# Fetching the first expert's second-layer weights after the attention instead of during it

**Profile.** The page is one execution under the profiler, slowest core; times in us unless marked ns, Lnnn a source line. Parts: engine busy times, 40 slices in busy tenths (PEclk is TensorE's granted clock), DMA queues, the critical chain, the costliest instruction groups (busy, mean ns, idle before and its releaser), DMA issues.

```text
span 768.4 us, 14782 instructions
## 1 busy us (share of the span) xinstructions
PE 753.6 (98%) x5399; PEld 704.9 (92%) x5399; DVE 485.5 (63%) x924; ACT 278.6 (36%) x506; POOL 89.6 (12%) x121
## 2 busy tenths in 40 slices
PE   8989999999999999999999999999999999999996
PEld 6878889999999999999899999999999999999994
DVE  5678888677576676666567777547654555553371
ACT  4445563465564555442133333211321221222021
POOL 2000064201100110100011100301110030111003
PEclk9999999999999999999999999999999999999998
DMA  9989856398788788698742777885544475545302
GB/s 173 225 208 252 212 182 226 93 356 273 256 299 296 230 300 283 217 368 296 288 135 72 273 262 282 292 301 192 173 170 170 172 275 218 187 156 189 153 1 82
DMA packets 116633, 168.81 MB, mean 220 GB/s; under 512 B 63982, under 2 KB 83475, under 8 KB 116563
## 3 DMA queue, kind: packets, MB, share of 16 engines
q1 hardware_dynamic: 111149, 156.90, 60.9%
q0 software_dynamic: 4176, 10.92, 4.4%
q10 hardware_dynamic: 1238, 0.08, 0.1%
HBM read 131.34 MB, written 36.54 MB: 218 GB/s over the span
## 4 chain that ended last, share of the span: by engine, by line
PE 87%; SPq 5%; DVE 4%; issue 1%; DMA 1%; ACT 1%; POOLq 0%; POOL 0%; DVEq 0%; ACTq 0%
PE pz L2205 34%; PE po L2230 19%; PE py L2142 14%; PE pu L2131 9%; SPq L598 3%; PE pu L2113 3%; PE pu L2121 2%; DMA k_in<-in_k_dram 1%; PE pscore L1857 1%; PE pout L1927 1%; PE px L2094 1%; PE pq L1880 1%; SPq L594 1%; PE pk L1880 1%; PE pstate_bank L1913 0%
## 5 line engine op out<-in xcount | busy, mean ns | idle before, releaser
L2205 PE MATMUL pz<-x_hi,w_hi 128*128 128x384 f32 x504 | 170.7, 339 | 0.3 <-DVE u L1716 0.3
L2205 PE MATMUL pz<-x_hi,w_lo 128*128 128x384 f32 x504 | 170.1, 338 | 0.0
L2205 PE MATMUL pz<-x_lo,w_hi 128*128 128x384 f32 x504 | 169.9, 337 | 0.0
L1716 DVE TENSOR_TENSOR u<-pz,p 128x384 f32<-128x384 f32 x72 | 40.2, 558 | 116.2 <-PE pz L2205 116.2
L2205 PEld LDWEIGHTS pz<-x_hi,w_hi 128*128 128x128 f32 x504 | 94.5, 188 | 3.7 <-DVE u L1716 0.6
L2205 PEld LDWEIGHTS pz<-x_lo,w_hi 128*128 128x128 f32 x504 | 94.8, 188 | 0.8
L2205 PEld LDWEIGHTS pz<-x_hi,w_lo 128*128 128x128 f32 x504 | 94.7, 188 | 0.1
L1142 ACT COPY p<-pz 128x384 f32<-128x384 f32 x36 | 17.3, 480 | 213.7 <-PE pz L2205 213.7
L2230 PE MATMUL po<-wo_hi,g_lo 128*128 128x512 f32 x216 | 84.2, 390 | 0.0
L2230 PE MATMUL po<-wo_hi,g_hi 128*128 128x512 f32 x216 | 84.2, 390 | 0.0
L2230 PE MATMUL po<-wo_lo,g_hi 128*128 128x512 f32 x216 | 84.2, 390 | 0.0
(11 more groups left out here) (267 smaller groups left out, 1339.2 us busy)
## 6 DMA issues: line engine op xcount, KB each, us to landing
land<-in_moe_w_dram SPq DMA_DIRECT2D x64, 512.0 KB, 7.6
w_hi<-bilinear_weights SPq DMA_DIRECT2D x31, 896.0 KB, 4.7
w_lo<-bilinear_weights SPq DMA_DIRECT2D x31, 896.0 KB, 7.0
bilinear_weights<-w_hi SPq DMA_DIRECT2D x12, 896.0 KB, 10.1
bilinear_weights<-w_lo SPq DMA_DIRECT2D x12, 896.0 KB, 11.2
wo_land<-in_moe_w_out_dram SPq DMA_DIRECT2D x18, 512.0 KB, 3.9
q_in<-in_q_dram SPq DMA_DIRECT2D x32, 128.0 KB, 3.4
k_in<-in_k_dram SPq DMA_DIRECT2D x32, 128.0 KB, 3.5
```

Source lines behind the costliest of these rows:

```text
L1716: nc.vector.tensor_tensor(dst, pz[n % 2][:, 0:T], more, ALU.add).then_inc(z_kept_dve, 1)
L2205: ins = nc.tensor.matmul(pz[n % 2][:, 0:T], w, m, start=(k in FRESH and j == 0 and i == 0), stop=(j == DH2 - 1 and i == 2), skip_group_che ...
```

**Old kernel.**

- median of 3 runs: 767.03 us (766.03 to 768.75)
- profiled execution: 770.35 us, of which the page's span is 768.4 us
- PE busy: 753.6 us, 98%
- DVE busy: 485.5 us, 63%
- ACT busy: 278.6 us, 36%
- granted clock of TensorE, mean: 0.997
- chain that ended last: PE 87%, SPq 5%, DVE 4%, issue 1%, DMA 1%, ACT 1%
- land<-in_moe_w_dram: 64 transfers of 512.0 KB, median 7.6 us to landing

**Computes.**

```python
def _attn_ref(q, k, v):                       # q, k, v: (4, 8, 576, 64) f32
    B, H, S, D_ = q.shape
    scale = 1.0 / np.sqrt(D_)
    scores = scale * np.matmul(q, k.transpose(0, 1, 3, 2))
    gamma = 1.0 - 2.0 ** (-5.0 - np.arange(H, dtype=np.float32))
    pos = np.arange(S)
    rel = pos[:, None] - pos[None, :]
    Dmat = np.where(rel >= 0, gamma[:, None, None] ** rel[None, :, :], 0.0)
    return np.matmul(scores * Dmat[None, :, :, :], v)

def _moe_ref(x, w_gate, w_output_gate, w1, w2):   # w1: (8, 512, 1024), w2: (8, 1024, 512)
    logits = x @ w_gate
    e_idx = np.argmax(logits, axis=1)
    ...                                       # gate_w: the softmax probability of e_idx
    eom = 1.0 / (1.0 + np.exp(-(x @ w_output_gate)))
    for e in range(E):
        mask = e_idx == e
        h = np.maximum(x[mask] @ w1[e], 0.0)
        ye = h @ w2[e]
        out[mask] = gate_w[mask, None] * eom[mask, e, None] * ye
    return out

def _moe2_ref(x, w_a, w_b, w_out):            # w_a, w_b: (512, 1536), w_out: (1536, 512)
    return (x @ w_a) * (x @ w_b) @ w_out

def reference(...):
    attn_out = _attn_ref(q, k, v)
    x = attn_out.transpose(0, 2, 1, 3).reshape(B * S, H * D)    # (2304, 512)
    return _moe2_ref(_moe_ref(x, ...), ...)
```

**Change tried.** Only the w1 units are now fetched and split during the attention. The four w2 units are fetched with the loads that the later experts use, once the early gather has landed (x_first), ahead of the last batch's last two stores of x. ScalarE rounds units 4 and 5 before it turns the first window out and 6 and 7 after that. VectorE subtracts all four in the first expert pass. TensorE begins with the w1 units split, and waits for one w2 unit at every second step of the first expert's down product.

```diff
--- before.py
+++ after.py
@@ -429,7 +429,7 @@
         gates_in = sem("gates_in")
         gates_squared = sem("gates_squared")
 
-        first_in = [sem("first_up_in"), sem("first_down_in")]
+        first_in = sem("first_up_in")
         unit_in = [sem(f"unit_in{u}") for u in range(UE)]
         hi_done = sem("hi_done")
         lo_done = sem("lo_done")
@@ -509,8 +509,8 @@
             if first:
                 return None
             if last:
-                return {1: (2, 4), 2: (3, 5), 3: (6, 6)}.get(c)
-            return {1: (b - 1, b * 2 - 2), 3: (b + (DC - 1), b * 2 - 1)}.get(c)
+                return {1: (2, 2), 2: (3, 3)}.get(c)
+            return {1: (b - 1, b - 1)}.get(c)
 
         def expert_windows(eng, e, b0, body):
 
@@ -604,17 +604,11 @@
 
 
 
-            def load_first(kind, i):
-
-                sp.wait_ge(first_in[kind], i * 16 + 16)
+            def load_first(i):
+
+                sp.wait_ge(first_in, i * 16 + 16)
                 sp.sem_inc(alone_sp, 1)
-                if kind == 0:
-                    src = w1.rearrange("e (d p) f -> p (e d) f", p=P)[:, bass.ds(i, 1), :]
-                    dst = land[0][:, bass.ds(i, 1), :]
-                else:
-                    src = w2.rearrange("e (g two p) n -> p (e g) two n", p=P, two=2)[:, bass.ds(i, 1), :, :]
-                    dst = land[0][:, bass.ds(i + DC, 1), :].rearrange("p u (g n) -> p u g n", g=2)
-                sp.dma_start(dst, src).then_inc(first_in[kind], 16)
+                sp.dma_start(land[0][:, bass.ds(i, 1), :], w1.rearrange("e (d p) f -> p (e d) f", p=P)[:, bass.ds(i, 1), :]).then_inc(first_in, 16)
 
 
             load_tile(0, 0, from_q_k_v[0:2])
@@ -631,11 +625,10 @@
                     store_tile(b, c)
                     sp.wait_ge(mixed, b * C + (c + 1))
                     load_tile(b + 1, c)
-                    if c >= C - 2:
-                        load_first(c - (C - 2), b)
-            for kind in range(2):
-                load_first(kind, B - 1)
-            for c in range(C):
+                    if c == C - 2:
+                        load_first(b)
+            load_first(B - 1)
+            for c in range(TOGETHER):
                 store_tile(B - 1, c)
 
             def load_unit(e, s, u):
@@ -649,6 +642,12 @@
                     src = w2.rearrange("e (g p) n -> p (e g) n", p=P)[:, bass.ds(e * (F // P) + g0, 2), :]
                     dst = dst.rearrange("p (g n) -> p g n", g=2)
                 sp.dma_start(dst, src).then_inc(unit_in[u], 16)
+
+            sp.wait_ge(x_first, 16 * WB)
+            for u in range(DC, UE):
+                load_unit(0, 0, u)
+            for c in range(TOGETHER, C):
+                store_tile(B - 1, c)
 
             def load_x2(pair):
 
@@ -1016,17 +1015,23 @@
                     if unit:
                         u = unit[0]
                         if last:
-                            act.wait_ge(first_in[u // DC], 16 * (u % DC) + 32)
+                            act.wait_ge(first_in, 16 * u + 32)
                         else:
-                            act.wait_ge(first_in[c // 3], b * 16 + 16)
+                            act.wait_ge(first_in, b * 16 + 16)
                         act.sem_inc(alone_act, 1)
                         nc.scalar.copy(w_hi[0][:, bass.ds(u, 1), :], land[0][:, bass.ds(u, 1), :]).then_inc(hi_done, 1)
 
             batches(act, batch)
             keep_x(B - 1, C - 1)
             round_x(C - 1)
-            act.wait_ge(first_in[1], 16 * DC + 16)
-            nc.scalar.copy(w_hi[0][:, UE - 1, :], land[0][:, UE - 1, :]).then_inc(hi_done, 1)
+
+            def first_high(u):
+
+                act.wait_ge(unit_in[u], 16)
+                nc.scalar.copy(w_hi[0][:, u, :], land[0][:, u, :]).then_inc(hi_done, 1)
+
+            for u in range(DC, DC + 2):
+                first_high(u)
 
 
             def turn_window(b, d, src):
@@ -1035,6 +1040,8 @@
 
             for d in range(DC):
                 turn_window(0, d, py[d])
+            for u in range(DC + 2, UE):
+                first_high(u)
 
             act.wait_ge(starts_ready, 1)
 
@@ -1053,7 +1060,7 @@
 
                 def high(u):
                     if first:
-                        act.wait_ge(unit_in[u], e * 16 + 16)
+                        act.wait_ge(unit_in[u], e * 16 + (16 if u < DC else 32))
                         nc.scalar.copy(w_hi[1 - s][:, u, :], land[1 - s][:, u, :]).then_inc(hi_done, 1)
 
                 def relu(f):
@@ -1217,8 +1224,7 @@
             dve.sem_inc(y_kept[1], 2)
             dve.sem_inc(y_stored, 16)
             dve.sem_inc(ids_stored, 16)
-            dve.sem_inc(first_in[0], 16)
-            dve.sem_inc(first_in[1], 16)
+            dve.sem_inc(first_in, 16)
             dve.sem_inc(h_lo_ready, NPU)
             dve.sem_inc(stage_stored, 32)
 
@@ -1616,18 +1622,20 @@
                 for f in range(NPU):
                     rest(f)
                     if first and e == 0 and f == 1:
-                        first_low(UE - 2, UE - 2)
+                        first_low(DC, DC)
                 if first and e == 0:
                     keep_slots()
+                    first_low(DC + 1, DC + 1)
                 if first and e > 0:
                     stage_combine(e - 1)
                     stage_low(e - 1, 0)
                 for f in range(NPU, NPU + 2):
                     rest(f)
                     if first and e == 0 and f == NPU:
-                        first_low(UE - 1, UE - 1)
+                        first_low(UE - 2, UE - 2)
                 if first and e == 0:
                     make_gates()
+                    first_low(UE - 1, UE - 1)
                 if first and e > 0:
                     stage_low(e - 1, 1)
                 low(0)
@@ -2095,7 +2103,7 @@
                 last.then_inc(xb_turned, 1)
 
 
-            pe.wait_ge(lo_done, UE - 2)
+            pe.wait_ge(lo_done, DC)
 
             def body(e, s, b):
 
@@ -2161,8 +2169,11 @@
                         turn_slots()
                 pe.wait_ge(y_kept[0], b * 2 + 2)
                 pe.wait_ge(y_kept[1], b * 2 + 2)
-                weights(UE)
+                if e > 0:
+                    weights(UE)
                 for f in range(FF):
+                    if e == 0 and f % 2 == 0:
+                        weights(DC + f // 2 + 1)
                     down(f)
                     if f >= 2 and f < 2 + DC:
                         if f == 2 and e == 0:
```

**Outcome.** About level: a run takes 0.17% less time than it did.

With the change the kernel takes 766.16 us (median of 21 runs, 764.71 to 767.90) against 767.07 us before (21 runs, 765.84 to 769.87). The ratio of the times is 0.9983, with a 95% interval of 0.9975 to 0.9990: 1.3 us faster, 0.8 to 1.9 us, where the medians themselves differ by 0.91 us. A later comparison of the same two kernels on one chip gave 765.60 against 766.85 us, ratio 0.9978 (0.9966 to 0.9990). The profiled execution took 765.67 us, with a span of 763.7 us. That is 4.7 us less than the span before, far more than the medians differ, so one pair of profiles can't be read as the gain.

What follows compares the result with a forecast made beforehand. The prediction took the attention loop as held partly by SyncE's queue and copies ahead of TensorE's next tile, its end by a VectorE chain. 2.9 less 0.1 gave 2.8 us: 767.0 to 764.2 us, range 762.0 to 767.0.

Steps and rivals of the forecast that it cites:

- a loop that gives back 2.9 us: Attention loop: waits of 3.2 us go with the moved fetch and copies; some become other waits, so 2.9 us counted.
- a first expert pass that costs 0.1 us: First expert pass: VectorE does four subtractions for two, 2.4 us more, mostly covered by slack; 0.1 us taken as cost.
- faster by over 0.3%: Whole kernel: outcome given chance 0.65, against 0.28 for within 0.3% and 0.07 for slower.
- the issue of the fetch: SyncE's queue in the attention loop: issuing the second fetch takes 0.42 us of the chain, which the change removes.
- the 512 KB in front of k: Attention loop, wait of 4.99 us for k_in: the fetch's 512 KB add perhaps 1 us, which the change removes.
- ScalarE's copy: Attention loop: the copy to w_hi after 56 us, 0.66 us on the chain, goes with the change.
- the fourth term: Attention loop: ScalarE's copy to w_hi after 80 us, 1.08 us on the chain, goes with the change.
- the attention's end costs nothing: Attention's end: four fetches need about 6 us, ScalarE copies 1.05 us more, but x_lo waits for VectorE's chain; cost zero.
- The tenths of margin: Second window's turning in the first expert pass: only some tenths of margin left for VectorE's extra subtractions; 0.1 us allowed.
- The way to a slower kernel: Second window's turning: late units or crowded VectorE stall TensorE 2.4 us or more, loop returns 1 us: 768.6 us; slower 0.07.

**Why the prediction was right in direction and too large in size.**

The forecast was 764.2 us, 2.8 us less than before, from a loop that gives back 2.9 us and a first expert pass that costs 0.1 us. Measured were 766.16 us against 767.07, a ratio of 0.9983 (0.9975 to 0.9990), so about 1.3 us: inside the range, and the likelier outcome by the chances given (faster by over 0.3%) did not come.

**The main cause of the gain is the boundary between the second and third batch of the attention, where the next k landed late and a copy of ScalarE stood behind it.** There TensorE stood between its last score of one batch and its first of the next for 6.11, 5.58 and 5.68 us in three profiles of the kernel before, and for 3.84 and 3.83 us in two with the change: 1.95 us by the means (5.79 less 3.84). Two things stood in one row. The next batch's k lands late, VectorE waits for it at the head of its queue with the previous tile's logits behind, and ScalarE copies x, state, xT, one second-layer unit and only then q.

The fetch made k late. From SyncE's issue of the last v ahead of the fetch to the landing of that k it is 9.18 to 9.44 us in the five profiles with the fetch there and 7.64 to 8.12 us in the three without, 1.4 us less by the means; the kernel before with that fetch alone left out has 8.12 us. The copy came on top. In the five profiles with ScalarE's copy in the row the first score follows the start of k's scaling by 5.95 to 5.96 us, and in the one without it in which k still lands late by 5.36 us: the copy is worth 0.59 us. With only VectorE's subtractions moved it stayed at 5.96 us and the kernel's time didn't move (ratio 1.0005, 0.9992 to 1.0018), so nothing points to the subtractions, though that interval would still hide 0.6 us.

The boundary alone flatters each part. It took 4.74 us with the fetch left out, 3.97 us with only the splitting moved and the fetch kept, and 5.24 us with only the subtractions moved, but it also shrinks when TensorE is held up earlier. With only the splitting moved the second batch itself took 25.54 us, where two profiles of the kernel before have 24.43 us. From the first batch's last score to the third's first, which takes in both, it is 30.01 and 30.11 us in those two (32.15 us in the first, long one), 29.93 us with only the fetch left out, 29.51 us with only the splitting moved, 29.66 us with only the subtractions moved, and 29.28 and 28.71 us with the change. So up to there the change gains 1.1 us against the later two profiles (1.8 us against all three). By their timed runs the kernels with the fetch or the splitting changed alone can't be told from the kernel before (ratios 0.9988 and 0.9992, both intervals reaching 1.0), so the share of each part rests on the traces.

The Trainium skill, "TensorE: Matmul & The Clock Gate", section "Architectural detail: the array is 16× 32×32, not 1× 128×128", calls the queues of ScalarE and VectorE strict first-in, first-out, while TensorE can pull weight loads ahead. The trace agrees: nothing of VectorE's logits or ScalarE's qT passed what stood before it, while TensorE stood idle for the q.

**Right: the fetch and the copy at that boundary, one by one.** I had counted 0.42 us for the issue of the fetch and some 1 us for the 512 KB in front of k, 1.42 us where 1.4 us were measured, and 0.66 us for ScalarE's copy, where 0.59 us were measured. Within the fetch two misses cancel, which is luck: it holds SyncE's queue for 0.7 us (2.02 to 2.07 us from that v to the next store with it, 1.31 us without), and the k behind it takes 4.89 us to land in place of 4.30 us, 0.6 us more.

**Too much: their sum, 2.08 us.** TensorE's own work between the two scores is 3.83 us. In the two profiles of the kernel before in which the second batch ran undisturbed the boundary took 5.58 and 5.68 us, so 1.75 to 1.85 us were to be had. That the means give 1.95 us, so near to 2.08, is partly the luck of the one long profile with 6.11 us.

**Wrong: the fourth term, 1.08 us for ScalarE's copy at the boundary of the third and fourth batch.** The row stood on the chain with its full length, so I added it in full, and took only 0.3 us off the whole sum of 3.2 us for other waits. But there k is not late, and TensorE has 3.82 us of its own work between the two scores. Before it took 4.09 to 4.10 us. The copy cost 0.28 us, in every profile that has it, and without it TensorE itself is the chain. With 1.8 and 0.28 the loop can give back 2.1 us, not 2.9, and stalls inside the second batch took 0.4 and 1.0 us of that in the two profiles with the change.

**Right: the attention's end costs nothing.** From the fourth batch's last score to the first h_lo of the expert pass, where VectorE releases TensorE's up products, it is 19.22 us before and 19.21 us after, though 2 MB are fetched there (251 GB/s for 90 GB/s between 106 and 116 us) and ScalarE has one copy more. Before and after, the chain of waits from 118 us to that h_lo is VectorE's own small steps alone.

**Right, with 0.1 us too much: the first expert pass.** VectorE does four subtractions of 1.21 us for two, and the pass takes 24.52 us for 24.54. The tenths of margin that I feared for at the second window's turning weren't spent: VectorE still waits 1.6 us in all there for ScalarE, after 2.2 us before. The way to a slower kernel that I had named, a stall of TensorE at that turning, didn't come; the 768.6 us that I gave for it is 0.2 us above its own terms, 767.0 and 2.4 less 1.0.

**Why the timed gain is smaller than 2.3 us.** From the second batch's last score to the expert pass the change saves 2.3 us in the profiles (71.98 us by the mean of three before, 69.67 us after), but the timed runs give 1.3 and 1.7 us in two comparisons (upper ends of the intervals 1.9 and 2.6 us). That milestone leaves out the second batch. From the first batch's last score to the first h_lo of the expert pass it is 96.34 and 96.22 us in the later two profiles of the kernel before and 95.10 and 94.55 us with the change: 1.45 us, in line with the timed runs. The first profile of the kernel before has 98.27 us. Its execution took 770.35 us, longer than any of the 21 timed runs (at most 769.87 us), and only one of 29 later runs was as long (770.77 us), so it isn't typical. It loses 1.6 us inside the second batch and 1.1 us behind the h_lo: from there to the last product it has 634.78 us, the other two have 633.66 and 633.61 us, and the changed kernel 633.37 and 633.61 us.

The second batch of the changed kernel took 25.44 and 24.88 us, 1.0 and 0.4 us over the undisturbed 24.43 us. These stalls have their causes ahead of what the change moves. In the first profile TensorE's larger gaps are at 28.25 and 37.50 us; in the second one it waits at 44.30 us for ScalarE, which stood waiting for a first-layer unit that both kernels fetch, issued at 36.04 us and 6.38 us on its way. The first fetch that the change moves is issued at 42.59 us or later in the kernel before. **Open:** how often such stalls come in either kernel, which two or three profiles can't tell, and with it how much of the 2.1 us a typical execution keeps.

**What to carry to other kernels.**

A row's length on the chain of waits is an upper bound of what taking it away gives. A tighter one is the distance between two milestones less the busiest engine's own work between them: here a 1.08 us row was worth 0.28. Where a late transfer, an in-order engine and a copy stand in one row, they add until another engine's work becomes the floor, so try the parts apart before you credit one of them. Put the first milestone ahead of any stall, as a wait that shrinks may only have moved to an earlier place: the boundary with only the splitting moved was 1.7 us shorter than in the two later profiles of the kernel before, the stretch with the second batch in it 0.5 us. And compare milestones over several profiles before you trust the difference of two spans: this pair said 4.7 us where the timed runs said 1.3.

**What the runs showed of the hardware.**

I hadn't expected the 5.95 us from the start of k's scaling to the next batch's first score to repeat within 0.01 us in five profiles of three kernels, while the second batch's last score moved by 1.8 us from profile to profile. The engines' part is rigid here; what varies is when transfers land and how long TensorE is held up on the way. The 2 MB of the moved fetches, four transfers of 512 KB issued at 105.44 us with two stores of x right behind them at 107.43 us, ran at 410 GB/s in their best slices, as the DMA answer after for 100 to 122 us shows (the 447 GB/s near its end belong to later fetches):

```profile
GB/s 220 138 179 227 4 164 186 268 194 78 4 22 82 287 346 410 410 410 376 354 335 223 376 402 369 145 0 7 4 0 0 0 0 0 67 149 395 365 447 387
```

The attention's loop, with the pieces of q, k and v, is slower with the queues as full. The DMA answer for 20 to 60 us in the third profile of the kernel before has 225 GB/s, and 23752 of 25096 packets under 512 B:

```profile
DMA packets 25096, 8.98 MB, mean 225 GB/s; under 512 B 23752, under 2 KB 23752, under 8 KB 25088
```

The Trainium skill, "DMA: Bandwidth & Descriptors", section "Specifications", puts the smallest transfer that runs at line rate at 512 B. The two stretches agree with it in direction, but no run here changed the packet size alone.
